# Logit bounds on VectorE, first logs ahead of the second bound, and loads in another order

**Profiler page.** The page is one execution under the profiler, slowest core; times in us unless marked ns, Lnnn a source line. Parts: engine busy times, 40 slices in busy tenths (PEclk is TensorE's granted clock), DMA queues, the critical chain, the costliest instruction groups (busy, mean ns, idle before and its releaser), DMA issues.

```text
span 456.4 us, 8938 instructions
## 1 busy us (share of the span) xinstructions
PE 424.8 (93%) x3459; PEld 399.1 (87%) x3459; DVE 326.9 (72%) x646; ACT 243.5 (53%) x482; POOL 129.6 (28%) x105
## 2 busy tenths in 40 slices
PE   2398899999999999999999999999999999999993
PEld 1276689999989899889999999988799999999993
DVE  2556789777887666777656888869477887887851
ACT  4064667766654546554556567646173373373340
POOL 1520232324323524323533356415012102102101
PEclk9679999999999999999999999999999999999998
DMA  8979973720022130020152002402748568568401
GB/s 268 405 267 385 363 240 98 243 82 2 4 79 73 63 83 1 6 77 19 36 201 76 1 19 71 138 1 77 268 126 310 154 220 303 151 216 301 157 17 35
DMA packets 30229, 64.33 MB, mean 141 GB/s; under 512 B 2132, under 2 KB 20972, under 8 KB 29792
## 3 DMA queue, kind: packets, MB, share of 16 engines
q1 hardware_dynamic: 23904, 49.41, 33.0%
q10 hardware_dynamic: 4480, 9.49, 5.5%
q0 software_dynamic: 1792, 4.73, 2.7%
HBM read 51.79 MB, written 12.62 MB: 141 GB/s over the span
## 4 chain that ended last, share of the span: by engine, by line
PE 85%; DVE 3%; issue 3%; DMA 3%; ACT 1%; POOL 1%; SPq 0%; POOLq 0%; ACTq 0%; DVEq 0%
PE acc L1570 23%; PE bank L1553 20%; PE bank L1679 6%; PE acc L1679 6%; PE bank L1601 6%; PE bankA L1601 6%; PE bankA L1530 3%; PE bankA L1468 3%; PE bankA L1437 2%; PE bankA L1553 2%; PE bank L1504 2%; DMA dispatched<-xa,slot 1%; PE acc L1530 1%; DMA nl<-in_f_logit 1%; PE acc L1582 1%
## 5 line engine op out<-in xcount | busy, mean ns | idle before, releaser
L586 POOL TENSOR_SCALAR mu<-mu 128x384 f32<-128x384 f32 x64 | 80.2, 1254 | 172.8 <-ACT mu L744 172.7
L1067 DVE TENSOR_TENSOR g_raw<-mh,ml 128x384 f32<-128x384 f32 x64 | 35.9, 562 | 49.1 <-ACT ml L752 48.8
L1174 DVE TENSOR_TENSOR w_lo<-stage,w_hi 128x768 fp32r<-128x768 f32 x64 | 59.7, 954 | 9.1 <-ACT w_hi L761 9.1
L1570 PE MATMUL acc<-w_out_hi,g_hi 128*128 128x392 f32 x192 | 65.5, 341 | 0.3 <-ACT lg L842 0.3
L1570 PE MATMUL acc<-w_out_hi,g_lo 128*128 128x392 f32 x192 | 65.2, 340 | 0.0
L1570 PE MATMUL acc<-w_out_lo,g_hi 128*128 128x392 f32 x192 | 65.2, 340 | 0.0
L1553 PE MATMUL bank<-xT_hi,w_in_hi 128*128 128x384 f32 x177 | 62.9, 356 | 0.3 <-DVE xT_lo L1041 0.2
L1553 PE MATMUL bank<-xT_lo,w_in_hi 128*128 128x384 f32 x177 | 59.5, 336 | 0.0
L1553 PE MATMUL bank<-xT_hi,w_in_lo 128*128 128x384 f32 x177 | 59.4, 336 | 0.0
L754 ACT ACTIVATE g_hi<-g_raw 128x384 fp32r<-128x384 f32 x64 | 33.6, 525 | 45.3 <-DVE g_raw L1067 45.3
L607 POOL DMA_INDIRECT out<-xa,tok x16 | 20.1, 1253 | 113.0 <-DVE xa L1213 112.7
(11 more groups left out here) (210 smaller groups left out, 1018.7 us busy)
## 6 DMA issues: line engine op xcount, KB each, us to landing
stage<-in_moe_w SPq DMA_DIRECT2D x16, 1536.0 KB, 7.8
qk<-in_qk SPq DMA_DIRECT2D x12, 512.0 KB, 3.9
dispatched<-far SPq DMA_DIRECT2D x4, 1158.0 KB, 11.9
vt<-in_v SPq DMA_DIRECT2D x12, 384.0 KB, 4.5
xs<-dispatched SPq DMA_DIRECT2D x8, 386.0 KB, 6.3
w_in_raw<-in_moe_w_in ACTq DMA_DIRECT2D x4, 768.0 KB, 10.4
w_turned<-in_moe_w_out_turned ACTq DMA_DIRECT2D x1, 3072.0 KB, 17.5
w_out_raw<-in_moe_w_out ACTq DMA_DIRECT2D x2, 1536.0 KB, 17.4
```

Source lines behind the costliest of these rows:

```text
L586: nc.gpsimd.tensor_scalar(mu[:, n % 2], mu[:, n % 2], E20, None, ALU.min).then_inc(s_um, 1)
L1067: vec.tensor_tensor(g_raw[:, (n - 1) % GR], mh[:, (n - 1) % 2], ml[:, (n - 1) % 2], ALU.mult).then_inc(s_g, 1)
L1174: vec.tensor_tensor(lo[:, part], stage[m][:, part], hi[:, part].bitcast(FP32), ALU.subtract).then_inc(s_lo, 1)
L1570: last = mm(acc_bank[j][:, 0:WO], gT[a][:, n % GR, j * P:(j + 1) * P], w[b][:, f], start=(f == 0 and a == b), stop=(f == NF1 - 1 and a == 1))
```

**Old kernel.**

| what | us |
|---|---|
| median of 3 runs (lowest, highest) | 457.21 (456.38, 461.64) |
| profiled execution, its own time | 458.15 |
| its span | 456.4 |
| busy in the span: PE, DVE, ACT, POOL | 424.8, 326.9, 243.5, 129.6 |

**Task.**

```
f = 1 / (1 + exp(-f_logit))                            # B=2, H=8, S=768, D=48
for t in range(S):                                     # gated linear attention
    state = f[t] * state + outer(k[t], v[t]);  y[t] = q[t] @ state
x = y as (1536, 384)
h = x @ w_in                                           # 384 x 2048
x = (h * tanh(log1p(exp(min(h, 20))))) @ w_out         # 2048 x 384
# then 8 experts, top 1: logits = x @ w_gate, scatter rows to their expert,
# relu(rows @ w1[e]) @ w2[e], scale by the gate, gather back
```

**Patch.** The bounds of groups 2 to 4 go from GpSimd to VectorE, and all bounds become items `limit` of their own. Group 1's log is written straight to `nl`, without VectorE's step (`PLAIN` 2 to 1). Group 0's log precedes group 1's bound on VectorE. The load of group 1's logits goes over ScalarE's queue, and on SP's queue the first q, k and v go ahead of the later logits. The flag is found ahead of the first scores. `w_gate` and the turned `w_out` are loaded in the opening instead of the prologue, and the second quarter of `w_in` in the prologue. The general form rereads what it then needs.

```diff
-PLAIN = 2
+PLAIN = 1
 def prologue_schedule():
-    return [("gate", 0), ("gate", 1), ("weights", 0), ("pre", 0), ("bound", 0), ("grow", 0), ("total", 0), ("largest", 0), ("mix", 0),
-            ("try", 0), ("flag", 0)]
+    return [("limit", 0), ("gate", 0), ("limit", 1), ("gate", 1), ("pre", 0), ("bound", 0), ("total", 0), ("largest", 0),
+            ("grow", 0), ("flag", 0), ("mix", 0), ("try", 0), ("weights", 0), ("limit", 2)]
 def first_schedule():
...
             out += [("pre", T + 1), ("grow", T + 1), ("mix", T + 1)]
+        if T < 2:
+            out.append(("limit", FIRST + 1 + T))
         out += [("gate", FIRST + T), ("state", T, 0), ("y", T), ("x", T)]
...
+        def load_f(k, engine):
+            a, b = GATES[k]
+            engine.dma_start(nl[:, a:b, 0:DM], f_in[:, a:b]).then_inc(s_f[k], 16)
...
-            load_f(0)
+            load_f(0, sp)
             sp.dma_start(cst[:, 0:CONST_SOON], consts[:, 0:CONST_SOON]).then_inc(s_cst, 16)
-            load_f(1)
             load_qkv(0)
-            for k in range(FIRST, len(GATES)):
-                load_f(k)
+            load_f(2, sp)
             load_qkv(1)
+            load_f(3, sp)
+            load_f(4, sp)
...
-                if item[0] == "gate":
-                    k = item[1]
-                    a, b = GATES[k]
-                    pool.wait_ge(s_f[k], 16)
-                    pool.wait_ge(s_nl, min(k - 1, PLAIN))
-                    if k - 2 >= PLAIN:
-                        pool.wait_ge(s_pl, k - 1 - PLAIN)
-                    x = fb[:, k % 2, 0:(b - a) * DM].rearrange("p (t n) -> p t n", t=b - a)
-                    nc.gpsimd.tensor_scalar(x, nl[:, a:b, 0:DM], -Y_MAX, None, ALU.max).then_inc(s_fbp, 1)
...
                 if part == 0:
                     load_w_in(0)
+                    load_w_in(1)
+                elif part == 1:
                     act.dma_start(w_gate_s[:], w_gate.rearrange("(c p) n -> p c n", p=P)).then_inc(s_wg, 16)
                     act.dma_start(w_turned[:], w_out_t.rearrange("(c p) f -> p c f", p=P)).then_inc(s_wt, 16)
-                elif part == 1:
-                    load_w_in(1)
                     load_w_out(0)
...
+            load_f(1, act)
             act.preload_act_table_set("natural_log_exp_and_others")
...
-            def bound(k):
+            def limit(k):
                 a, b = GATES[k]
                 dve.wait_ge(s_f[k], 16)
+                if k >= 2:
+                    dve.wait_ge(s_nl, min(k - 1, PLAIN))
+                if k - 2 >= PLAIN:
+                    dve.wait_ge(s_pl, k - 1 - PLAIN)
                 x = fb[:, k % 2, 0:(b - a) * DM].rearrange("p (t n) -> p t n", t=b - a)
                 vec.tensor_scalar(x, nl[:, a:b, 0:DM], -Y_MAX, None, ALU.max).then_inc(s_fb, 1)
...
-                if k == 0:
-                    for i in range(FIRST):
-                        bound(i)
```

More of the change, by code:

```diff
@@ L381, in build @@
         s_zero, s_init = sem("out_zeroed"), sem("slots_cleared")
-        s_fbp = sem("later_logit_bounded")
         s_again, s_exact = sem("logits_in_again"), sem("logs_exact")
@@ L460, in build @@
         wog_turned = b1.rearrange("p (j q e) -> p q j e", j=NF1 // QUARTERS, q=QUARTERS)[:, :, :, 0:E]
+        def load_f(k, engine):
+            a, b = GATES[k]
+            engine.dma_start(nl[:, a:b, 0:DM], f_in[:, a:b]).then_inc(s_f[k], 16)
         @block.sync
         def _(sp):
-            def load_f(k):
-                a, b = GATES[k]
-                sp.dma_start(nl[:, a:b, 0:DM], f_in[:, a:b]).then_inc(s_f[k], 16)
             def load_qkv(T):
@@ L573, in _ @@
             for item in OPENING + BODY + TAIL:
-                if item[0] == "gate":
-                    k = item[1]
-                    a, b = GATES[k]
-                    pool.wait_ge(s_f[k], 16)
-                    pool.wait_ge(s_nl, min(k - 1, PLAIN))
-                    if k - 2 >= PLAIN:
-                        pool.wait_ge(s_pl, k - 1 - PLAIN)
-                    x = fb[:, k % 2, 0:(b - a) * DM].rearrange("p (t n) -> p t n", t=b - a)
-                    nc.gpsimd.tensor_scalar(x, nl[:, a:b, 0:DM], -Y_MAX, None, ALU.max).then_inc(s_fbp, 1)
-                elif item[0] == "up" and item[1] < NG * NF1:
+                if item[0] == "up" and item[1] < NG * NF1:
                     n = item[1]
@@ L649, in gate @@
                 x = fb[:, k % 2, 0:(b - a) * DM]
[L650 to L653, removed]
+                act.wait_ge(s_fb, k + 1)
                 nc.scalar.activation(x, x, ACT.Exp, scale=-1.0).then_inc(s_fe, 1)
@@ L660, in gate, with logits_again @@
                                          ).then_inc(s_pl, 1)
-            def logits_again():
-                for k in range(PLAIN, len(GATES)):
+            def logits_again(gates):
+                for i, k in enumerate(gates):
                     a, b = GATES[k]
-                    if k >= PLAIN + 2:
-                        act.wait_ge(s_exact, k - 1 - PLAIN)
+                    act.wait_ge(s_pl, k + 1 - PLAIN)
+                    if i >= 2:
+                        act.wait_ge(s_exact, i - 1)
                     act.dma_start(fb[:, k % 2, 0:(b - a) * DM].rearrange("p (t n) -> p t n", t=b - a), f_in[:, a:b]
@@ L874, in _ @@
                 with act.Else():
-                    logits_again()
+                    logits_again(range(FIRST, len(GATES)))
                     run(BODY + TAIL, True, TG)
             with act.Else():
+                logits_again(range(PLAIN, FIRST))
                 run(OPENING + BODY + TAIL, True)
@@ L899, in gate @@
                     return
-                if k == 0:
-                    for i in range(FIRST):
-                        bound(i)
                 a, b = GATES[k]
-                dve.wait_ge(s_fn, k + 1)
+                dve.wait_ge(s_fn, k + 1 if k < PLAIN else k + 1 - (FIRST - PLAIN))
                 x = fb[:, k % 2, 0:(b - a) * DM].rearrange("p (t n) -> p t n", t=b - a)
@@ L907, in gate, with exact_logs @@
                                          ).then_inc(s_nl if k < PLAIN else s_pl, 1)
-            def exact_logs():
-                for k in range(PLAIN, len(GATES)):
+            def exact_logs(gates):
+                for i, k in enumerate(gates):
                     a, b = GATES[k]
-                    dve.wait_ge(s_again, 16 * max(k + 1 - PLAIN, 2))
+                    dve.wait_ge(s_again, 16 * max(i + 1, min(2, len(gates))))
                     x = fb[:, k % 2, 0:(b - a) * DM].rearrange("p (t n) -> p t n", t=b - a)
@@ L1307, in run @@
                 for item in items:
-                    if item[0] == "gate":
+                    if item[0] == "limit":
+                        limit(item[1])
+                    elif item[0] == "gate":
                         gate(item[1], unsafe)
@@ L1368, in _ @@
                 with dve.Else():
-                    exact_logs()
+                    exact_logs(range(FIRST, len(GATES)))
                     run(BODY + TAIL, True, TG)
             with dve.Else():
+                exact_logs(range(PLAIN, FIRST))
                 run(OPENING + BODY + TAIL, True)
@@ L1808, in _ @@
                 with pe.Else():
-                    pe.wait_ge(s_exact, len(GATES) - PLAIN)
+                    pe.wait_ge(s_exact, len(GATES) - FIRST)
                     run(BODY + TAIL, True, TG)
             with pe.Else():
+                pe.wait_ge(s_exact, FIRST - PLAIN)
                 run(OPENING + BODY + TAIL, True)
```

**Estimate beforehand.** The first 45 us were taken as bound by serial waits through VectorE, ScalarE and short matmuls, TensorE nearly always busy afterwards. Savings 2.4 + 4.0 + 0.7 = 7.1 us off 457.2 gave about 450.2 us, range 446.5 to 454.5.

**Outcome.** Run time went down by 0.6%.

| | before | after |
|---|---|---|
| median of 18 runs each (lowest to highest), us | 457.88 (456.38 to 462.25) | 455.83 (453.30 to 457.06) |
| ratio | | 0.994, 95% interval 0.9918 to 0.9963 |
| profiled execution, its own time, us | 458.15 | 454.31 |
| its span, us | 456.4 | 452.5 |

The change is a gain of about 2 us by the medians (by the interval of the ratio, 1.7 to 3.8), well short of the 7 that were forecast. The profiled execution of the changed kernel is one of its quicker ones: the two profiled executions differ by 3.84 us, the medians by 2.05.

A forecast was written before the change was run, and what follows sets the result against it.

The forecast's parts named there:

- what the start saves should reach the end almost whole: After the first 45 us TensorE is nearly always busy, so time saved at the start should carry to the end.
- the later turned weights are needed only in the body, with room to spare: Loading the turned weights later was claimed harmless, since only the body needs them; no cost was counted.
- Group 0's log ahead of group 1's bound: At the start on VectorE: first matmul can begin near 5.3 instead of 8.1 us; 2.4 us counted.
- The part that the forecast gave back for group 1's log on ScalarE: Group 1's exponential and log before chunk 0's exponentials on ScalarE take back some of the gain, leaving 2.4 us.
- GpSimd's bounds: Two bounds from 11.32 us slow VectorE's products kd and qd through the same memory; removing them gives back 4.0 us.
- VectorE's three bounds: Bounds added to VectorE, an estimated 0.8 us each, mostly in its idle time; nothing counted.
- The flag ahead of the scores: The flag's transpose and two VectorE steps, between first scores and branch, now run before the scores; 0.7 us saved.
- the branch of 1.17 us: The branch behind chunk 0's scores was expected to stay in place, with no saving counted.
- The strongest way to the other side: Turned weights ahead of other loads on ScalarE's queue land too late, holding TensorE some 10 us; end near 460 us.

**Why the forecast of 450.2 us was too low.**

The forecast was 7.1 us off 457.2, won in the first 23 us and carried to the end (the difference is 450.1; the 450.2 is 0.1 off its own sum). Measured are 2.05 us. The gain at the start came, and more of it than forecast; most of it was given back in the opening.

**The main cause.** ScalarE is held while it issues the third and fourth quarter of `w_in`: 2.94 and 4.75 us, against 0.98 for both before. The copy TensorE waits for, that of chunk 2's grown k, stands behind these issues: its input was ready at 28.36 us, it began at 32.74, and TensorE stands for 5.06 us instead of 0.72; the matmuls behind the gap then take 1.95 us longer than before. With only the last three loads issued one chunk later, and all else as changed, the gap was 0.72 us, the granted clock of TensorE from 32 to 40 us 1.00 instead of 0.65, and the kernel took 451.52 us instead of 455.83, 6.0 below the 457.51 of the kernel before, measured beside it. The DMA engines were as full in that run (411 GB/s against 410 from 24 to 32 us), so it is the held engine that costs, not full DMA engines by themselves.

**The step that failed** is the one that said "what the start saves should reach the end almost whole", with its support, "the later turned weights are needed only in the body, with room to spare". The second is true: the turned weights, issued at 18.91 us, landed 13.8 us later, and their first reader came at 48.17 us. But the forecast asked only when the data are needed, and not what stands behind them. It treated an issue on ScalarE as free. The opening now reaches the last loads 9.1 us earlier (24.44 instead of 33.54), 5.5 us behind the issue of the 3072 KB of turned weights; in the kernel before these had been issued at 9.38 us and had landed 17.5 us later, well ahead of the last loads. With the turned weights put back into the prologue alone, the kernel took 452.86 us, about 3 us less, and ScalarE was still held for 5.2 us: part of the loss is the new place of that load; the rest, as far as is known, is that the opening runs ahead of its loads at all, which no run changed alone.

**Group 0's log ahead of group 1's bound, counted as 2.4 us:** measured 1.9. The first matmul began at 6.21 us and not near 5.3, because the first logits came only at 4.00 us instead of 3.21 (the log on ScalarE began at 4.95 us instead of 4.16), and VectorE took up the matmul's sums at 8.91 instead of 10.79. The part that the forecast gave back for group 1's log on ScalarE was not needed: chunk 0's first exponential began at 8.22 us, 0.03 behind its matmul, as before. That the load of group 1 on a second queue slows the first load was not tested.

**GpSimd's bounds, counted as 4.0 us:** the two products measured 0.68 and 0.69 us instead of 2.52 and 2.89, which is 4.04. The reading was right: with the bounds back on GpSimd alone, a product begun inside a bound took 2.57 us, one begun just ahead of a bound 0.69, and the kernel 458.43 us, 2.6 more than the changed kernel, with ScalarE held somewhat longer as well. The Trainium skill's page "SBUF — State Buffer", section "SBUF: two separate sides", says that VectorE with two inputs in SBUF and a GpSimd instruction that reads SBUF take the port they share for a whole instruction, whoever starts first. This pair of rows agrees, and so do the two products of the kernel before: all three that began inside a bound ended 0.30 to 0.32 us behind its end. That is less than the 0.69 us that such a product takes alone, which the rows do not explain.

**VectorE's three bounds, counted as nothing** at an estimated 0.8 us each, took 1.34 us each. They stand nowhere on the chain of waits, so the nothing was right and the estimate was not.

**The flag ahead of the scores, counted as 0.7 us:** the branch of 1.17 us, which was to stay in place, went too. The flag is known at 11.61 us, the opening's first matmuls follow the transposes at 14.28 us without a gap.

**Chunk 0's scores** took 1.16 us here instead of 2.08, which nobody counted on. It is not the change's doing with any safety: with the same start and other loads moved, three runs showed 2.08 again and one 1.23. The granted clock does not tell them apart, 1.00 from 12.3 to 13.3 us with 1.16 us and with 2.08. So this gain, and that of the transposes behind it (0.82 us instead of 1.04), may be luck of the traced execution. Sum at the start, roughly, from rows: 1.88 + 4.04 + 0.72 + 1.17 + 0.92 + 0.22 for the transposes = 8.95, against 8.84 measured.

**The strongest way to the other side,** as the forecast had it, was that the later turned weights come too late for the body, hold TensorE for some 10 us and end near 460 us. It named the right load and the wrong victim: not a reader of the turned weights in the body, but the engine that issues loads behind them in the opening.

**What stays open.** How much must be outstanding before an issue waits was not measured as such. With the turned weights sent from GpSimd's queue, ScalarE was held nonetheless (6.22 and 3.71 us, 457.12 us), while SP issued its loads of 384 and 512 KB in 0.33 us beside it; in the changed kernel, too, SP issued 512 KB in 0.33 us in the middle of ScalarE's 4.75. So the limit seems to belong to the queue, but it isn't a matter of the bytes in that queue alone. The run with the last loads moved has a median 2.5 us above the 449 that the gap and its sequel would give. Its traced execution, in which the body begins 6.0 us earlier, took 448.48; what the slower three did otherwise no trace shows.

**What to carry to other kernels.**

A load that is not needed for long is not free if an engine on the critical path issues it: look in the timeline at how long each issue takes and at what stands behind it in program order, and put bulk loads where that engine has nothing urgent next, not merely early or late. When a change makes a stage come sooner, go through what that stage issues: its queues have had less time to drain. And move a held load with care: on SP's queue the same three loads held chunk 4's q and k instead, and the kernel took 457.73 us.

**What the runs showed of the hardware.**

- Issuing one load of 768 KB took ScalarE from 0.38 to 5.61 us, and one of 512 KB took SP 0.33 us or, behind three loads moved to its queue, 9.25. The Trainium skill, page "DMA: Bandwidth & Descriptors", section "Issuing engines are not separate DMA queues", calls the time to initiate a DMA usually small relative to the DMA; in the changed kernel, 4.75 us of issue were not small for a load of which the four of its kind landed 7.6 to 16.0 us after issue.
- Two queues with work moved equal numbers of packets, not of bytes: 199 and 201 packets, 1.63 and 0.31 MB in 6.2 us. The same page, section "Queues, rings and completion order", says that a DMA engine goes round its queues by packets; these rows agree.
- TensorE's matmuls for chunk 2's state and y took 1.55 and 3.01 us behind 5.06 us of standing still, 0.88 and 1.73 behind 0.72 us, in one kernel with two places for three loads; from 33 to 36 us the granted clock was 0.50 in the first case and 1.00 in the second. Behind 2.54 us, with the turned weights back in the prologue, they took 0.88 and 3.21, and the clock of that stretch was 0.50. In the kernel with the turned weights on GpSimd's queue, where TensorE stood for 6.76 us, it was 0.50 from 32 to 40 us. That is the lower of the two levels (1.2 of 2.4 GHz).
